# A three-stage mixer kernel: a new order for the tiles of the first stage, with projections hosted in them

**Profile.** One profiled execution on the slowest core, in us unless ns is written; L12 is line 12 of the kernel. 1 busy time (PEld: TensorE's weight loads), 2 busy tenths in 40 slices (PEclk: granted clock), 3 DMA queues, 4 the chain that ended last, 5 costly groups with the idle time before them and its releaser, 6 DMA issues. The chain is left out here.

```text
span 385.3 us, 7526 instructions
## 1 busy us (share of the span) xinstructions
PE 355.7 (92%) x2920; PEld 308.3 (80%) x2920; DVE 207.4 (54%) x439; ACT 168.4 (44%) x377; POOL 68.1 (18%) x79
## 2 busy tenths in 40 slices
PE   8979699998788999999977988999999999999996
PEld 3668577787676988988855878979899899899896
DVE  4976968765479778687887543641121321132122
ACT  7377364544467677476666433431111111111110
POOL 4353545430001111000543340000000000000000
PEclk9998799999999999999998999999999999999999
DMA  7962335300604133030342110000000100010001
GB/s 220 269 203 70 110 111 141 106 2 1 165 0 125 43 75 91 2 74 10 84 111 73 43 62 0 2 1 3 0 2 0 68 2 0 2 68 2 0 0 70
DMA packets 12067, 23.19 MB, mean 60 GB/s; under 512 B 1504, under 2 KB 8416, under 8 KB 12032
## 3 DMA queue, kind: packets, MB, share of 16 engines
q1 hardware_dynamic: 10832, 19.22, 17.7%
q10 hardware_dynamic: 864, 1.97, 1.7%
q0 software_dynamic: 336, 1.51, 1.4%
HBM read 17.59 MB, written 1.97 MB: 51 GB/s over the span
## 5 line engine op out<-in xcount | busy, mean ns | idle before, releaser
L1572 PE MATMUL psS<-w_ch_hi,rT_lo 128*128 128x320 f32 x144 | 44.5, 309 | 0.0
L1572 PE MATMUL psS<-w_ch_lo,rT_hi 128*128 128x320 f32 x144 | 44.4, 309 | 0.0
L1572 PE MATMUL psS<-w_ch_hi,rT_hi 128*128 128x320 f32 x144 | 44.3, 308 | 0.0
L1271 DVE SCALAR_TENSOR_TENSOR rT_lo<-psB,rT_hi 128x512 fp32r<-128x512 f32 x18 | 12.5, 692 | 49.1 <-ACT rT_hi L908 49.1
L1271 DVE SCALAR_TENSOR_TENSOR rT_lo<-psBcell,rT_hi 128x512 fp32r<-128x512 f32 x18 | 12.5, 692 | 47.3 <-ACT rT_hi L908 47.3
L822 ACT ACTIVATE pr<-psS,negmax 128x768 f32<-128x768 f32 (+5 forms) x48 | 30.1, 638 | 12.7 <-issue 8.7
L908 ACT ACTIVATE rT_hi<-psBcell 128x512 fp32r<-128x512 f32 x18 | 10.8, 599 | 52.1 <-PE psBcell L1282 52.1
L908 ACT ACTIVATE rT_hi<-psB 128x512 fp32r<-128x512 f32 x18 | 10.8, 599 | 50.6 <-PE psB L1282 50.6
L1282 PE MATMUL psS<-ks,qs 128*128 128x512 f32 (+3 forms) x128 | 30.1, 361 | 0.0
L1141 DVE TENSOR_REDUCE negmax<-psS 128x1 f32<-128x768 f32 (+5 forms) x48 | 27.5, 616 | 4.2 <-PE psS L1467 4.2
L1572 PEld LDWEIGHTS psS<-w_ch_hi,rT_hi 128*128 128x128 f32 x144 | 27.0, 188 | 1.3
(11 more groups left out here) (305 smaller groups left out, 910.9 us busy)
## 6 DMA issues: line engine op xcount, KB each, us to landing
kq<-in_k_q SPq DMA_DIRECT2D x24, 160.0 KB
ks<-ks SPq DMA_DIRECT2D x8, 384.0 KB, 4.3
vone<-in_v SPq DMA_DIRECT2D x12, 164.0 KB
sig<-in_og ACTq DMA_DIRECT2D x6, 320.0 KB, 7.4
knat<-in_kn SPq DMA_DIRECT2D x12, 160.0 KB
raw<-in_w_ch SPq DMA_DIRECT2D x6, 320.0 KB, 2.9
out_x<-fin SPq DMA_DIRECT2D x12, 160.0 KB, 1.9
raw<-in_w_tok SPq DMA_DIRECT2D x4, 384.0 KB, 4.1
```

The source lines that it names most:

```text
L1271: nc.vector.scalar_tensor_tensor(rT[t % RR][1][:, :], ps[:, :], 0.0, as_f32(rT[t % RR][0][:, :]), ALU.max, ALU.subtract).then_inc(free(key ...
L1572: last = nc.tensor.matmul(ps[:, 512 * (a % 2):512 * (a % 2) + D], lw, rw, start=(m == 0 and j == 0), stop=(m == CM - 1 and j == 2))
```

**Starting point.**

- median of 3 runs: 386.39 us (385.67 to 386.73)
- profiled execution, its own time: 387.18 us
- its span: 385.3 us
- TensorE busy: 355.7 us, 92% of the span
- VectorE, ScalarE, GpSimd busy: 207.4, 168.4, 68.1 us
- mean granted TensorE clock: 0.981
- granted clock from 40 to 50 us: 0.66
- TensorE busy from 90 to 110 us: 14.05 us of 20

**Reference program.**

```python
# 1: a gated recurrence per batch and head
for t in range(S):
    m_new = maximum(f[t] + m, i[t])
    f_stab, i_stab, m = exp(f[t] + m - m_new), exp(i[t] - m_new), m_new
    C = f_stab * C + i_stab * outer(v[t], k[t])
    n = f_stab * n + i_stab * k[t]
    y[t] = sigmoid(o[t]) * (C @ q[t]) / maximum(abs(n @ q[t]), 1.0)
# 2: 4 attention experts, each token mixes its 2 best by softmax of x @ w_gate
q, k, v = x @ wq[e], x @ wk[e], x @ wv[e]
out += gate[:, e] * (softmax(causal(q @ k.T / 8)) @ v) @ wo[e]
# 3: a mixer over tokens and then channels
u = x + (relu(x.T @ w_tok1) @ w_tok2).T
out = u + relu(u @ w_ch1) @ w_ch2
```

**Change tried.** The first four tiles keep their order; then batch 0's chunks 2 to 5 come ahead of batch 1's. A tile's state is found by its batch and chunk, and a batch's last chunk makes no state. The six v projections of batch 0 sit in turns 6 to 11, its first k and q projections in turns 8, 9, 11 and 12, in the buffers of the decays (S1) and of the scores (S0). The first two attention scores come between the last transposes. All six sigmoid parts are made before the first decay; half of their loads go to SyncE's queue behind tile 0. The sigmoids lie in the region of x, x is stored tile by tile, and the first pair's q and k have a place free of tile buffers. The gates' last part and the weight pieces move earlier, some small steps change places.

```diff
-        tail = {NT - 1: v0[0:1], NT: v0[1:3] + [k0], NT + 1: [v0[3], k1, q0], NT + 2: [q1] + v0[4:]}
-        seq = [(t % B) * CHUNKS + t // B for t in range(NT)]
-        NS = NT - B
+        EARLY_V = {CHUNKS + c: v0[c] for c in range(CHUNKS)}
+        EARLY_QK = {NT - 4: k0, NT - 3: q0, NT - 1: k1, NT: q1}
+        seq = [b * CHUNKS + c for c in range(2) for b in range(B)]
+        seq += [b * CHUNKS + c for b in range(B) for c in range(2, CHUNKS)]
...
+            if t in EARLY_V:
+                order.append(EARLY_V[t])
             if 1 <= t <= NT:
                 order.append(("cell", t - 1))
-                if t - 1 < NS:
+                if t in EARLY_QK:
+                    order.append(EARLY_QK[t])
+                if keeps(t - 1):
                     order.append(("state", t - 1))
...
-            order += tail.get(t, [])
+            if t > NT:
+                order.append(("att", t - NT - 1))
...
-        CHAIN_A = {0: 2, 3: 3}
-        CHAIN_B = {1: 2, 4: 3}
-        FIRST_CUT = {1: 2, 4: 3}
-        SECOND_CUT = {2: 2, 5: 3}
-        first_at = {3 + 2 * j: j for j in range(N_FIRST)}
+        CHAIN_A = {0: 2, 2: 3}
+        CHAIN_B = {1: 2, 3: 3}
+        FIRST_CUT = {1: 2, 3: 3}
+        SECOND_CUT = {2: 2, 4: 3}
+        first_at = {2: 0, 3: 1, 5: 2, 7: 3}
...
                 if t == 0:
+                    for r in OG_ORDER[OG_ACT:]:
+                        og_load(sp, r)
...
             for t in range(NT):
+                if t in SECOND_CUT:
+                    gate_left(SECOND_CUT[t])
                 if t >= B:
...
                     nc.gpsimd.tensor_tensor(qg[t % 2][:, :, :], kq[t % RA][:, 1, :, :], eg[t % 2][:, :, :], ALU.mult).then_inc(qg_ok, 1)
-                if t in SECOND_CUT:
-                    gate_left(SECOND_CUT[t])
...
+            sigmoids(OG_ORDER[OG_ACT:])
+            nc.scalar.activation(warm[:, 2:3], warm[:, 1:2], ACT.Exp)
...
                     y_evac(t - 1)
+                if t in SECOND_CUT:
+                    cut(SECOND_CUT[t], True)
+                if t in EARLY_QK:
+                    qk_hi(EARLY_QK[t])
                 if t + 1 < NT:
                     decay(t + 1)
...
-                if t == SIG_AT:
-                    sigmoids(OG_ORDER[OG_EARLY:])
```

More of the change, by code:

```diff
@@ L132, in mlstm_moe_mixer @@
         GR = 3 * BH
+        X2_AT = sizes[0] - 2 * 4 * NT * D
+        QK_AT = X2_AT - 2 * 4 * 3 * S
         main.at(0)
@@ L139, in mlstm_moe_mixer @@
             vone.append(main(f"vone{r}", [P, VW]))
-            if r == RA - 2:
-                EARLY = main.pos
         selx = tok_reg("selx", [P, BH * P], BF16)
@@ L146, in mlstm_moe_mixer @@
         gc_parts = tok_reg("gc_parts", [P, 2, S], BF16)
-        sig = main("sig", [P, NT, D])
         dec = [main(f"dec{r}", [P, H, P]) for r in range(2)]
@@ L151, in mlstm_moe_mixer, with state_at @@
         qg = [main(f"qg{r}", [P, PAIRS, P]) for r in range(2)]
+        assert main.pos <= main.base + QK_AT
+        main.at(X2_AT)
         eg = [main(f"eg{r}", [P, PAIRS, P]) for r in range(2)]
         RC = 2 * B
+        def state_at(t):
+            return 2 * (seq[t] // CHUNKS) + chunk(t) % 2
         cst = [main(f"cst{r}", [P, CW]) for r in range(RC)]
@@ L163, in mlstm_moe_mixer @@
         keep = keep_flat[:, :].rearrange("p (c t) -> p c t", c=CHUNKS)
+        x_reg.at(4 * NT * KC * P)
+        sig_all = x_reg("sig", [P, NT, KC * P])
         x_reg.at(0)
-        xT = [x_reg(nm, [P, KC, TOK], F32R) for nm in ("xT_hi", "xT_lo")]
+        xT = [x_reg(nm, [P, NT, KC, P], F32R) for nm in ("xT_hi", "xT_lo")]
         w_reg.at(0)
@@ L170, in mlstm_moe_mixer @@
         w_out_s = [wo_reg(nm, [P, EPAIRS, D], F32R) for nm in ("w_out_hi", "w_out_lo")]
-        main.at(0)
+        main.at(QK_AT)
         qs, ks = [], []
         for x in range(E):
+            if x == 2:
+                assert main.pos <= main.base + X2_AT
+                main.at(0)
             qs.append(main(f"qs{x}", [P, S], F32R))
             ks.append(main(f"ks{x}", [P, 2, S], F32R))
-            if x == 1:
-                assert main.pos <= EARLY
         ve = [w_reg(f"ve{b}", [P, CHUNKS, E * EH]) for b in range(B - 1)] + [main("ve_last", [P, CHUNKS, E * EH])]
@@ L186, in mlstm_moe_mixer @@
         y_last = [[main(f"y_{nm}{r}", [P, 2, P], F32R) for nm in ("hi", "lo")] for r in range(2)]
-        X2_AT = sizes[0] - 2 * 4 * NT * D
-        assert main.pos <= main.base + X2_AT, main.pos - main.base - X2_AT
+        assert main.pos <= main.base + QK_AT, main.pos - main.base - QK_AT
         main.at(X2_AT)
@@ L263, in mlstm_moe_mixer, with chunk, prev, keeps @@
         v0 = v_steps(0)
-        tail = {NT - 1: v0[0:1], NT: v0[1:3] + [k0], NT + 1: [v0[3], k1, q0], NT + 2: [q1] + v0[4:]}
-        TAIL_LIST = [key for t in tail for key in tail[t]]
-        seq = [(t % B) * CHUNKS + t // B for t in range(NT)]
-        NS = NT - B
+        EARLY_V = {CHUNKS + c: v0[c] for c in range(CHUNKS)}
+        EARLY_QK = {NT - 4: k0, NT - 3: q0, NT - 1: k1, NT: q1}
+        seq = [b * CHUNKS + c for c in range(2) for b in range(B)]
+        seq += [b * CHUNKS + c for b in range(B) for c in range(2, CHUNKS)]
+        def chunk(t):
+            return seq[t] % CHUNKS
+        def prev(t):
+            return seq.index(seq[t] - 1)
+        def keeps(t):
+            return chunk(t) < CHUNKS - 1
+        def n_keep(t):
+            return sum(keeps(i) for i in range(t + 1))
+        def n_decay(t):
+            return sum(keeps(i) and chunk(i) > 0 for i in range(t + 1))
+        NS = n_keep(NT - 1)
         order = [("expo", 0)]
@@ L330, in x2_after @@
             return pair_rows(w) if units[2 * w][1] == EPAIRS - 1 else ()
-        order += [("att", 0), ("att", 1)]
         for u_ in range(NU + 3):
@@ L368, in mlstm_moe_mixer @@
             kind = key[0]
-            if kind == "att" or key in TAIL_LIST:
+            if kind == "att":
                 take(key, ("S0", "S1"))
+            elif key in EARLY_V.values():
+                take(key, ("S1",))
+            elif key in EARLY_QK.values():
+                take(key, ("S0",))
             elif kind == "scores":
@@ L424, in mlstm_moe_mixer @@
         OP = 6
-        OG_ORDER = [0, 3, 1, 4, 2, 5]
-        OG_EARLY = 2
+        OG_ORDER = [0, 3, 1, 2, 4, 5]
+        OG_ACT = 3
         og_in = [sem(f"og_in{r}") for r in range(OP)]
@@ L486, in mlstm_moe_mixer @@
             piece_at.setdefault(XT_LAST + 1 + (j - N_TOK) * (NU + 2 - XT_LAST) // (NPIECE - N_TOK), []).append(j)
-        SIG_AT = 2
         GATE_PARTS = [(0, P), (P, 2 * P), (2 * P, 4 * P), (4 * P, S)]
-        CHAIN_A = {0: 2, 3: 3}
-        CHAIN_B = {1: 2, 4: 3}
-        FIRST_CUT = {1: 2, 4: 3}
-        SECOND_CUT = {2: 2, 5: 3}
-        first_at = {3 + 2 * j: j for j in range(N_FIRST)}
+        CHAIN_A = {0: 2, 2: 3}
[3 more added lines that the diff above has]
+        first_at = {2: 0, 3: 1, 5: 2, 7: 3}
         sp_pieces = [[]] + [list(range(N_FIRST + RW * f, N_FIRST + RW * (f + 1))) for f in range(3)]
@@ L510, in early_free, with sig @@
         def early_free(eng):
-            after_pe(eng, ("cell", NT - 2))
-            eng.wait_ge(qg_ok, NT - 1 - B)
+            after_pe(eng, ("cell", NT - 1))
+            eng.wait_ge(qg_ok, NT - B)
             eng.wait_ge(vw_ok, NS)
+        def sig(part):
+            return sig_all[:, part, 0:D]
         def y_parts(w):
@@ L537, in piece_load, with og_load @@
                 eng.dma_start(dst, src).then_inc(piece_sem(j), 16)
+        def og_load(eng, r):
+            part = slice(r * NT // OP, (r + 1) * NT // OP)
+            eng.dma_start(sig(part), og[:, part, :]).then_inc(og_in[r], 16)
         block = ctx.enter_context(nc.Block())
@@ L556, in load_qk @@
                         sp.wait_ge(qg_ok, t - RA - B + 1)
-                    if t - RA < NS:
+                    if keeps(t - RA):
                         after_pe(sp, ("state", t - RA))
-                        sp.wait_ge(vw_ok, t - RA + 1)
+                        sp.wait_ge(vw_ok, n_keep(t - RA))
                 for half in range(2):
@@ L572, in _ @@
                 load_kv(t)
+                if t == 0:
+                    for r in OG_ORDER[OG_ACT:]:
+                        og_load(sp, r)
             for f in range(PHASES):
@@ L623, in _ @@
             nc.gpsimd.tensor_copy(ident_b[:, :], ident[:, :]).then_inc(consts, 1)
-            nc.gpsimd.memset(gc_parts[:, :, :], 0.0).then_inc(parts_zero, 1)
-            nc.gpsimd.tensor_copy(ident_r[:, :], ident[:, :]).then_inc(consts, 1)
+            nc.gpsimd.memset(gc_parts[:, :, 0:P], 0.0).then_inc(parts_zero, 1)
+            nc.gpsimd.memset(kq[1][:, :, :, :], 0.0).then_inc(kq_zero[1], 1)
+            pool.wait_ge(parts_ok, 1)
             for r in range(RA):
@@ L640, in gate_parts @@
                     .then_inc(parts_ok, 1)
-            pool.wait_ge(parts_ok, 1)
+            nc.gpsimd.memset(gc_parts[:, :, P:S], 0.0).then_inc(parts_zero, 1)
             for r in range(2, RA):
```

(102 more changed lines are left out.)

**Outcome.** The kernel now needs 3.1% more time.

The changed kernel took 398.38 us (median of 4 runs, 398.18 to 399.92), the kernel before 386.56 us on the same chip (385.67 to 387.48): a ratio of 1.031, 95% interval 1.028 to 1.035. It is 11.8 us slower.

What follows compares the result with a forecast made beforehand. TensorE was taken to set the pace in the first 108 us, at 5.60 us per undisturbed tile. Terms 1.5 + 1.0 + 3.0 + 2.5 - 2.0 - 1.0 gave 5.0 us saved, 386.4 to 381.4 us, range 375.5 to 387.5.

Steps and rivals of the forecast that it cites:

- the one on the end: Last turns: of idle waits of 1.42 us (projection's buffer) and 1.58 us (first softmax), 2.5 us would go.
- the work only moves: Hosted projections: they are moved, not removed, so their TensorE time stays.
- The first hosted projection's wait for the third weight piece: First hosting tile: projection ready 1.4 us after scores, piece later on GpSimd, so some 2 us of waiting, counted as 2.0 lost.
- The stalls for the gates: Two early tiles: 1.5 us off a GpSimd wait plus 1.0 for lower clock; 3.0 of 5.87 us in the other.
- The new start: Kernel start: all six sigmoid parts must land before the first decay, counted as 1.0 us lost.
- one batch's states chain tile to tile within 5.60 us: Reordered tiles: one batch's consecutive chunks chain state to state, which should fit within 5.60 us; no cost counted.
- The forecast's way to end slower: Tiles: third piece a tile late, gate chain still stalling; 3.0 us unsaved, 5.6 more lost, near 390; any slowdown 0.17.

**Why the prediction was wrong.**

Main cause: the first projections of the attention were moved out of the last turns, where TensorE was idle for 5.95 of 27.81 us and their work covered other engines' chains, into tiles in which it was already busy for 28.39 of 29.23 us. With this hosting undone (the projections and the first two attention scores back behind the last tiles) and all the rest of the change kept, the kernel took 386.67 us, 0.9997 of the kernel before (interval 0.9965 to 1.0029), against 398.38 with it. The cause is shown as a whole; of its parts, the waits in the tiles and the lost cover at the end are shown each by a run, the share of the clock by rows. The new place of the first attention scores was only ever undone together with that of the k and q projections, so their shares are not separated.

The step that failed was the one on the end. The forecast said that the work only moves, that 2.5 us of idle time at the end would go, and that 2.0 us of waiting for a weight piece would be the price in the tiles: 0.5 us saved from the seventh scores to the first transpose of softmax probabilities. That stretch took 66.13 us, against 57.04 before the change and 55.20 with the hosting undone. The work did only move: with the v projections hosted alone and without a wait, they cost the tiles about 1.0 us each, 4.05 us for four. But taking out the work that fills the last turns did not take out their idle time.

- In the last turns, from the last tile's scores to the first transpose of softmax probabilities, the waits that TensorE's timeline names add up to 0.99 + 1.35 + 1.44 + 1.56 = 5.34 us with the hosting undone and to 0.89 + 2.76 + 0.60 + 3.56 = 7.81 us with it. Two are queue places: VectorE evacuates the last q projection before it normalises tile 10, and ScalarE does the first softmax before it doubles the last tile's columns. With both swapped the kernel took 396.04 us, 2.3 us less by the medians and some 4 by the ratios to the kernel before; in its profiled execution the last turns were 3.25 us shorter (21.83 against 25.08). So these places hold a part, not the whole.
- The rest is the cover itself. With only the v projections in the tiles, one turn later and with no wait there, four of them had left the last turns, 4.05 us of work, and the last turns became only 0.52 us shorter, with 6.75 us of waits and a granted clock of 0.89; that kernel was still 1.0% slower than the kernel before.
- The granted clock in the last turns fell from 1.00 to 0.81. The first two attention scores, run at the lower of the two levels (1.2 instead of 2.4 GHz; the granted clock was 0.50 from 110 to 118 us), show it in the groups of TensorE's instructions (count, busy time, mean ns), first in the changed kernel and then with the hosting undone:

```profile
L1331 PE MATMUL psS<-ks,qs 128*128 128x512 f32 (+2 forms) x12 | 4.4, 517 | 0.0
```

```profile
L1335 PE MATMUL psS<-ks,qs 128*128 128x512 f32 (+2 forms) x12 | 2.4, 334 | 0.1
```

The other terms:

- The first hosted projection's wait for the third weight piece was put at 2 us and took 2.10; the piece started 1.72 us after the scores, just as reckoned. What was left out were the waits of the v projections for the low part of x, 0.56, 0.69, 0.56 and 0.89 us, and one of 0.28 us of the scores for a k projection's buffer. VectorE makes the low part of x behind a normalisation; in one of these turns it ended at 69.40 us, 2.0 us after the scores began (67.40), and the projection stood right behind the scores. With the v projections one turn later all these waits but the 0.28 were gone, and the ratio to the kernel before fell from 1.031 to 1.015.
- The stalls for the gates were to give 5.5 us, 2.5 in one tile and 3.0 in another. From the second to the seventh scores it took 33.45 us instead of 36.13, so 2.68 were saved. The first of the two tiles gave 2.19 (6.89 us instead of 9.08), the wait of 1.82 us for GpSimd being gone and one of 1.22 us for VectorE standing in its place. The second gave 1.78 (9.69 instead of 11.47): its wait of 3.36 us for VectorE went, but one of 2.44 us for GpSimd's last gate part took its place, again with a lowered clock (0.86 from 40 to 50 us). Two tiles beside them became 1.29 us longer.
- The new start, with all six sigmoid parts ahead of the first decay, was put at 1.0 us. The first scores came 2.14 us later and the second 3.08. No wait of TensorE there names the sigmoids: the gates' loads landed later, VectorE's first running sum started at 8.22 us instead of 6.70, TensorE's wait for it was 2.12 us instead of 0.91, and the clock behind it was 0.83 instead of 1.00 from 10 to 20 us. With the old start put back alone the kernel took 398.72 us, no gain: its second visit of the sigmoids makes a wait of its own in turn 3.
- That one batch's states chain tile to tile within 5.60 us was right: with the hosting undone the tiles from the eighth on start 5.59, 5.16, 5.60 and 5.61 us apart, and no wait for a state shows. With hosting and start both undone, the new order took 385.58 us, 0.9955 of the kernel before (0.9919 to 0.9991). The forecast's way to end slower, a weight piece that comes a tile late and a gate chain that still stalls, near 390 us, is not what happened.

The sum over the stretch from the seventh scores to the first transpose of probabilities: 66.13 us against 55.20 with the hosting undone, 10.93 more. Named waits make 4.19 + 2.47 = 6.66 of it (in the tiles 2.10 + 0.56 + 0.28 + 0.69 + 0.56 against none, in the last turns 7.81 against 5.34). The attention scores above make 2.0. Of the last 2.3 us some 1.4 lie in the tiles. This is an estimate: TensorE was busy there for 9.30 us more (36.87 against 27.57), while five v projections of 1.0 us and two steps of the k and q projections of 1.4 us make 7.9. The rest lies in other rows of the last turns at the lower clock.

**What to carry to other kernels.**

Before moving work to "fill" a stretch, read the busy time of the engine in both stretches, the one that gives and the one that takes: here the tiles had TensorE busy for 28.39 of 29.23 us, the last turns for 21.86 of 27.81. Work that stands between the steps of a latency chain is its cover; taken out, the chain shows as waits, and the clock can go with them. Hosted work is best placed a step after its last input is ready (one turn later the ratio here fell from 1.031 to 1.015), and its evacuation behind the steps of the chain in each in-order queue (two such swaps brought it to 1.021).

**What the runs showed of the hardware that was not expected.**

A VectorE product of 128x320 that mostly takes 0.49 us took 4.00 us once in the changed kernel, while GpSimd ran one product or sum after the other; in the kernel before the longest took 2.57 us. The two timelines:

```profile
37.72 0.49 DVE L1083 TENSOR_TENSOR xn<-xm,sig 128x320 f32<-128x320 f32 x1
...
43.22 4.00 DVE L1083 TENSOR_TENSOR xn<-xm,sig 128x320 f32<-128x320 f32 x1
```

```profile
42.83 1.29 POOL L707 TENSOR_TENSOR qg<-kq,eg 128x512 f32<-128x512 f32 x1
44.08 0.46 POOL L711 TENSOR_TENSOR ctmp<-cst,eg 128x164 f32<-128x164 f32 x1
44.50 1.14 POOL L689 TENSOR_TENSOR gc_parts<-gc_left,gc_cut 48x512 bf16<-48x512 f32 x1
45.61 1.26 POOL L707 TENSOR_TENSOR qg<-kq,eg 128x512 f32<-128x512 f32 x1
```

It ended at 47.22 us, 0.35 us after the last of the four GpSimd rows that it met. The Trainium skill, page "SBUF — State Buffer", section "Who interferes with whom", says that a VectorE instruction with two SBUF inputs contends with a GpSimd instruction that reads SBUF, and that the order of issue decides which of them is blocked; the trace agrees, with 4.00 us beside 0.49 for a product that started 0.39 us after the first of these GpSimd rows, while those kept about their usual length. It also shows that VectorE can be held up through several GpSimd instructions.

The same wait did not always cost the same clock. In the turn with 2.10 us of waiting for the weight piece the changed kernel was granted 1.00 (51.87 to 60.79 us); with 2.09 us in the same place the kernel with the two steps swapped was granted 0.84 (51.97 to 62.44 us), and its turn took 1.55 us longer (10.47 against 8.92). The runs do not show why.

The new order of the loads held up the small loads of the gates: with three loads of 320 KB instead of two early on ScalarE's queue, and three more behind the first tile on SyncE's, VectorE's first running sum started at 8.22 us instead of 6.70. With the old start put back it was 6.93, with the new start kept and the hosting undone 8.31. Which of the loads did it was not separated. The Trainium skill, page "Trainium Kernel Development and Optimization", section "Key Constraints", says that loads from different engines' queues run on the same DMA engines and interleave; these four numbers fit that, while no run here shows the interleaving itself.
